# One joined key block ahead of the exponential in a windowed attention, with v above and v differences in its value product

## The edit

With a window of 128 keys, query row r of a tile sees of the key tile above only columns c > r, and of its own only c <= r, so that for every column just one of the two blocks holds a live score. VectorE now lays the two into one block of 128 columns with a minimum (the biased scores are held negated), ahead of the exponential (`join1`, two heads at a time, 16 calls a batch row). The exponential, the scaling and the transposes then work on 128 columns instead of 256; for the last tile on 128 instead of 192.

The value product becomes `P v_above + (P * mask) (v_own - v_above)`. GpSimd makes the differences `v_step` once a batch row (four of 512 columns) and a triangle mask once. ScalarE copies the transposed block of four heads out of PSUM in one instruction, and VectorE multiplies that copy by the mask into the second half of `pt`; before, both copied from PSUM, each its own half. The number of value products is the same. Tile 0, which has one key block, works as before.

The normalisation of tiles 0 to 2 (`norm_v`) moves from VectorE to GpSimd, right behind the reciprocal root; `vn` gets room for all tiles, in the place of `vn_lo`. The rounding `high_vn` and the remainder `low_vn` of these tiles move from within the ten steps to the time behind them.

```diff
+def slots1(g):
+    at = units1(g)[0][0] % SLOTS1
+    return slice(at, at + len(units1(g)))
...
         vn_lo = sb("vn_lo", [P, NT, DM], F32R, at + 4 * NT * DM)
+        vn = sb("vn", [P, NT, DM], F32, at + 4 * NT * DM)
...
-        vn = sb("vn", [P, 2, DM], F32, at + 8 * DM)
+        vn_last = sb("vn_last", [P, DM], F32, at + 8 * DM)
...
+        v_step = sb("v_minus_v_of_tile_above", [P, NT - 1, H, D], F32)
+        diag = sb("keys_up_to_query", [P, P], F32)
...
+        def joined1(b, g):
+            return (NG1 - 4) * b + g - 3
+        def columns1(g):
+            return 2 * P if G1[g][0] < NT - 1 else P
+        def t1_bank(g):
+            return 2 + (g % 2 if G1[g][0] == 0 else g // 2 % 2)
...
@@ -475,12 +495,24 @@
                         link(nc.gpsimd.memset(before[:, e, 0:e], 1.0))
                     nc.gpsimd.memset(rank[:], 0.0).then_inc(s_tab, 1)
+            nc.gpsimd.memset(diag[:], 1.0).then_inc(s_diag, 1)
+            pool.wait_ge(s_diag, 1)
+            nc.gpsimd.affine_select(out=diag[:], in_=diag[:], compare_op=ALU.is_ge, fill=0.0, base=0,
+                                    pattern=[[1, P]], channel_multiplier=-1).then_inc(s_diag, 1)
+            def v_steps(b, t):
+                pool.wait_ge(s_v_in[t - 1], 16 * (b + 1))
+                pool.wait_ge(s_v_in[t], 16 * (b + 1))
+                if t == NT - 1:
+                    pool.wait_ge(s_vz if b else s_vz0, b if b else 1)
+                nc.gpsimd.tensor_tensor(v_step[:, t - 1], v_in[:, t], v_in[:, t - 1], ALU.subtract).then_inc(s_vd, 1)
             def scale1(b, g):
-                i, w = G1[g][0], width1(ORDER1[G1[g][0]])
+                i = G1[g][0]
                 pool.wait_ge(s1_rc, NG1 * b + g + 1)
                 for u, h in units1(g):
-                    p = ring[:, u % SLOTS1, 0:w]
+                    p = ring[:, u % SLOTS1, 0:P]
                     last = nc.gpsimd.tensor_scalar(p, p, r1[:, i % 2, h:h + 1], 0.0, ALU.mult, ALU.add)
                 last.then_inc(s1_sd, 1)
@@ -498,32 +530,38 @@
                     nc.gpsimd.tensor_tensor(rstd[0:r, i % 2, :], veps[0:r, i % 2, :], neghalf[0:r, :],
                                             ALU.pow).then_inc(s1_rs, 1)
+                def norm_v(i):
+                    pool.wait_ge(s1_rs, NT * b + i + 1)
+                    nc.gpsimd.tensor_scalar(vn[:, ORDER1[i], :], v_sb[:, i % 2, :], mv[:, i % 2, 0:1], rstd[:, i % 2, :],
+                                            ALU.subtract, ALU.mult).then_inc(s1_vn, 1)
                 def low_vn(i, half):
                     qb, c = ORDER1[i], slice(DM // 2 * half, DM // 2 * (half + 1))
                     r = rows(qb)
                     pool.wait_ge(s1_vh, NT * b + i + 1)
-                    nc.gpsimd.tensor_tensor(vn_lo[0:r, qb, c], vn[0:r, i % 2, c], vn_hi[0:r, qb, c].bitcast(F32),
+                    nc.gpsimd.tensor_tensor(vn_lo[0:r, qb, c], vn[0:r, qb, c], vn_hi[0:r, qb, c].bitcast(F32),
                                             ALU.subtract).then_inc(s1_vl, 1)
                 for m in range(ND1):
                     for g in (2 * m + 3, 2 * m + 4):
                         if g < NG1:
                             scale1(b, g)
+                    if first and m % 2 and m // 2 + 1 < NT:
+                        v_steps(0, m // 2 + 1)
                     if first and m in TABLES_AT:
                         tables(TABLES_AT.index(m), 2 * m + 5)
                     for i in range(NT - 2):
                         if m == 2 * i + 4 + first:
                             rstd_of(i)
-                        if m == 2 * i + 6 + first:
-                            low_vn(i, 0)
-                            low_vn(i, 1)
+                            norm_v(i)
                 pool.wait_ge(s1_xl, NT * (b + 1))
                 nc.gpsimd.tensor_copy(xs[:, :, 0:LAST], x_hi[:, :, S - LAST:S])
                 nc.gpsimd.tensor_copy(xs[:, :, LAST:P], x_lo[:, :, S - LAST:S]).then_inc(s1_xs, 1)
-                rstd_of(NT - 2)
-                for i in range(NT - 3, NT - 1):
+                for i in range(NT - 1):
                     low_vn(i, 0)
                     low_vn(i, 1)
+                    if i == 0:
+                        rstd_of(NT - 2)
                 rstd_of(NT - 1)
                 for i in range(8):
...
@@ -566,11 +604,18 @@
                     by = wgt[:, i, e:e + 1] if qb < NT - 1 else wgt_last[:, e // 2:e // 2 + 1]
                     nc.gpsimd.tensor_scalar(p, p, r3[:, i % 2, e:e + 1], by, ALU.mult, ALU.mult).then_inc(s3_sd, 1)
-                for w in range(U3):
+                for w in range(2 * E):
                     scale3(w)
                 if more:
-                    for g in range(3):
-                        scale1(b + 1, g)
+                    for t in range(1, NT - 1):
+                        v_steps(b + 1, t)
+                for w in range(2 * E, U3):
+                    scale3(w)
+                if more:
+                    v_steps(b + 1, NT - 1)
+                    scale1(b + 1, 0)
+                    scale1(b + 1, 1)
+                    scale1(b + 1, 2)
             row(0, True, True)
...
@@ -582,10 +627,13 @@
         def _(act):
             def exp1(b, g):
-                i, w = G1[g][0], width1(ORDER1[G1[g][0]])
+                i = G1[g][0]
+                if i:
+                    act.wait_ge(s1_cb, joined1(b, g))
                 for u, h in units1(g):
-                    x = ring[:, u % SLOTS1, 0:w]
-                    act.wait_ge(s1_bi, U1 * b + u + 1)
+                    x = ring[:, u % SLOTS1, 0:P]
+                    if i == 0:
+                        act.wait_ge(s1_bi, U1 * b + u + 1)
                     nc.scalar.activation(x, x, ACT.Exp, bias=neg1[:, u % SLOTS1:u % SLOTS1 + 1], scale=-1.0,
                                          accum_out=sum1[:, i % 2, h:h + 1]).then_inc(s1_ex, 1)
...
@@ -622,13 +670,11 @@
             def row(b, first, more):
                 def copy_pt1(m):
-                    qb, hs = ORDER1[m // 2], G1[2 * m][1]
-                    act.wait_ge(s1_t, NG1 * b + 2 * m + 1)
+                    n = (1 if m < 2 else 2) * columns1(2 * m)
+                    act.wait_ge(s1_t, NG1 * b + 2 * m + (1 if m < 2 else 2))
                     if m:
-                        act.wait_ge(s1_pv, NG1 * b + 2 * m - 1)
-                    for r, c0, c1 in regions(qb, keys1(qb), len(hs)):
-                        last = nc.scalar.copy(pt[0:r, 0, c0:c1], bank[0:r, 2, c0:c1])
-                    last.then_inc(s1_h, 1)
+                        act.wait_ge(s1_pv, NG1 * b + 2 * m)
+                    nc.scalar.copy(pt[:, 0, 0:n], bank[:, t1_bank(2 * m), 0:n]).then_inc(s1_h, 1)
                 def high_x(i):
...
@@ -683,13 +730,11 @@
                     n = m - first
                     if n % 2 and 3 <= n < ND1 - 1:
                         relu_v((n - 3) // 2)
-                    if n % 2 and n >= 5:
-                        high_vn((n - 5) // 2)
                 high_x(NT - 1)
-                if first:
-                    high_vn(NT - 3)
                 for i in range(5):
                     relu_u(i)
+                    if i < 3:
+                        high_vn(i)
                     if i == 1:
                         relu_v(NT - 2)
...
@@ -858,6 +903,15 @@
                                                    scalar=3.0e38, op0=ALU.add, op1=ALU.min,
                                                    accum_out=neg1[:, u % SLOTS1:u % SLOTS1 + 1]).then_inc(s1_bi, 1)
+            def join1(b, g):
+                if g >= NG1 or G1[g][0] == 0:
+                    return
+                n = P if G1[g][0] < NT - 1 else LAST
+                dve.wait_ge(s1_bi, U1 * b + units1(g)[-1][0] + 1)
+                x = ring[:, slots1(g), :]
+                nc.vector.tensor_tensor(x[:, :, 0:n], x[:, :, 0:n], x[:, :, P:P + n], ALU.min).then_inc(s1_cb, 1)
             def reciprocal1(b, g):
...
@@ -916,13 +970,20 @@
             def row(b, first, more):
                 def copy_pt1_second(m):
-                    qb, hs = ORDER1[m // 2], G1[2 * m + 1][1]
-                    dve.wait_ge(s1_t, NG1 * b + 2 * m + 2)
+                    n = 2 * columns1(2 * m)
                     if m:
                         dve.wait_ge(s1_pv, NG1 * b + 2 * m)
-                    for r, c0, c1 in regions(qb, keys1(qb), len(hs)):
-                        last = nc.vector.tensor_copy(pt[0:r, 1, c0:c1], bank[0:r, 3, c0:c1])
-                    last.then_inc(s1_h2, 1)
+                    if m < 2:
+                        dve.wait_ge(s1_t, NG1 * b + 2 * m + 2)
+                        nc.vector.tensor_copy(pt[:, 0, 2 * P:4 * P], bank[:, 3, 0:2 * P]).then_inc(s1_h2, 1)
+                        return
+                    if m == 2 and first:
+                        dve.wait_ge(s_diag, 2)
+                    dve.wait_ge(s1_h, ND1 * b + m + 1)
+                    nc.vector.tensor_tensor(pt[:, 1, 0:n].rearrange("p (h r) -> p h r", h=4),
```

(83 more changed lines are left out.)

## The program it belongs to

```python
# first stage: q, k, v of (4, 8, 576, 64)
scores = scale * np.matmul(q, k.transpose(0, 1, 3, 2))
rel = pos[:, None] - pos[None, :]
bias = slopes[:, None, None] * (-np.abs(rel))[None, :, :]
mask = (rel >= 0) & (rel < 128)
scores = np.where(mask, scores + bias[None], -1000000000.0)
scores = scores - np.max(scores, axis=-1, keepdims=True)
attn = np.exp(scores)
attn = attn / (np.sum(attn, axis=-1, keepdims=True) + 1e-09)
x = np.matmul(attn, v)
# second stage
h = np.maximum(x @ w_in, 0.0); u, v = h[..., :512], h[..., 512:]
v_n = (v - mu) / np.sqrt(var + 1e-06)
gated = u * (np.einsum('ts,bsd->btd', w_spatial, v_n) + b_spatial[None, :, None])
...
```

## The kernel as it stood

| | before |
|---|---|
| time, median of 3 runs | 510.14 us (510.04 to 512.35) |
| the profiled execution | 509.63 us, span 507.8 us |
| PE busy | 492.6 us (97%) |
| PE weight load busy | 425.1 us (84%) |
| DVE busy | 301.7 us (59%) |
| ACT busy | 275.9 us (54%) |
| POOL busy | 200.4 us (39%) |
| chain that ended last | PE 74%, DVE 14%, ACT 5%, issue 3% |
| DMA | 28.51 MB, mean 56 GB/s |

### Profiler output for the unedited kernel

One profiled execution on the slowest core, in us unless ns is written; L12 is line 12 of the kernel. 1 busy time (PEld: TensorE's weight loads), 2 busy tenths in 40 slices (PEclk: granted clock), 3 DMA queues, 4 the chain that ended last, 5 costly groups with the idle time before them and its releaser, 6 DMA issues.

```text
span 507.8 us, 10924 instructions
## 1 busy us (share of the span) xinstructions
PE 492.6 (97%) x3981; PEld 425.1 (84%) x3981; DVE 301.7 (59%) x1124; ACT 275.9 (54%) x828; POOL 200.4 (39%) x376
## 2 busy tenths in 40 slices
PE   8899999999999999999999999999999999999997
PEld 5677998998776789999876789999876779999875
DVE  6986773566766743246766762246777664235683
ACT  6876472446577643245567754235567663235554
POOL 4665432212434533433334553251244454161331
PEclk9999999999999999999999999999999999999999
DMA  7948020013110240004111070002301000000111
GB/s 216 326 109 254 3 83 1 1 36 106 43 53 2 61 127 1 1 1 113 50 32 43 2 188 1 1 1 48 114 24 53 1 3 1 1 0 13 36 43 52
DMA packets 31785, 28.51 MB, mean 56 GB/s; under 512 B 5810, under 2 KB 24242, under 8 KB 31732
## 3 DMA queue, kind: packets, MB, share of 16 engines
q1 hardware_dynamic: 31732, 27.82, 18.8%
HBM read 20.74 MB, written 4.72 MB: 50 GB/s over the span
## 4 chain that ended last, share of the span: by engine, by line
PE 74%; DVE 14%; ACT 5%; issue 3%; POOL 2%; DMA 1%; SPq 0%; DVEq 0%; ACTq 0%; POOLq 0%
PE bank L1254 14%; PE bank L1255 13%; PE bank L1256 13%; PE bank L1241 7%; PE bank L1284 6%; PE bank L1324 5%; PE bank L1515 4%; PE bank L1493 4%; PE bank L1475 4%; ACT p L748 2%; DVE neg L1039 2%; DVE k_lo L1141 1%; PE bank L1260 1%; DVE ring L857 1%; DVE q L1136 1%
## 5 line engine op out<-in xcount | busy, mean ns | idle before, releaser
L484 POOL TENSOR_SCALAR ring<-ring,r 128x256 f32<-128x256 f32 (+2 forms) x144 | 67.9, 483 | 83.0 <-DVE r L868 82.6
L567 POOL TENSOR_SCALAR p<-p,r,wgt 128x128 f32<-128x128 f32 (+3 forms) x64 | 38.1, 607 | 97.6 <-DVE wgt_last L1085 42.4
L589 ACT ACTIVATE ring<-ring,neg 128x256 f32<-128x256 f32 (+2 forms) x144 | 67.9, 474 | 13.9 <-DVE neg L857 13.7
L748 ACT ACTIVATE p<-bank,neg 128x128 f32<-128x128 f32 (+4 forms) x72 | 39.1, 547 | 47.0 <-DVE neg L1039 46.9
L857 DVE CUSTOM_DVE_ANT_0 ring<-bank,bias 128x256 f32<-128x256 f32 (+1 forms) x128 | 43.9, 385 | 16.5 <-PE bank L1241 16.1
L532 POOL TENSOR_TENSOR g_lo<-uT,g_hi 128x288 fp32r<-128x288 f32 x32 | 27.2, 872 | 42.6 <-ACT g_hi L710 42.6
L1284 PE MATMUL bank<-ident,ring 128*128 128x128 f32 (+1 forms) x256 | 37.8, 282 | 4.7 <-POOL ring L484 4.7
L1241 PE MATMUL bank<-k,q 64*128 64x256 f32 (+2 forms) x320 | 38.7, 369 | 1.2 <-DVE neg L857 0.8
L1324 PEld LDWEIGHTS bank<-pt,v_in 128*64 128x64 f32 x576 | 28.2, 136 | 13.6 <-issue 11.3
L1284 PEld LDWEIGHTS bank<-ident,ring 128*128 128x128 f32 (+1 forms) x256 | 26.9, 138 | 14.8 <-POOL ring L484 7.7
L1254 PE MATMUL bank<-g_hi,w_c_hi 128*128 128x288 f32 x128 | 38.5, 301 | 0.6
(11 more groups left out here) (184 smaller groups left out, 1402.5 us busy)
## 6 DMA issues: line engine op xcount, KB each, us to landing
v_in<-v SPq DMA_DIRECT2D x16, 256.0 KB, 4.0
out<-o_sb SPq DMA_DIRECT2D x16, 256.0 KB, 2.0
q<-qT SPq DMA_DIRECT2D x15, 256.0 KB, 4.7
k<-kT SPq DMA_DIRECT2D x15, 256.0 KB, 5.7
w_in_raw<-w_in SPq DMA_DIRECT2D x4, 512.0 KB, 6.5
w_cat_raw<-wcat SPq DMA_DIRECT2D x1, 1544.0 KB, 7.8
w_spatial_raw<-wsT SPq DMA_DIRECT2D x1, 1152.0 KB, 9.9
k_hi<-k_hi SPq DMA_DIRECT2D x8, 144.0 KB, 2.5
```

Of the source, the lines that this page charges most:

```text
L484: last = nc.gpsimd.tensor_scalar(p, p, r1[:, i % 2, h:h + 1], 0.0, ALU.mult, ALU.add)
L567: nc.gpsimd.tensor_scalar(p, p, r3[:, i % 2, e:e + 1], by, ALU.mult, ALU.mult).then_inc(s3_sd, 1)
L589: nc.scalar.activation(x, x, ACT.Exp, bias=neg1[:, u % SLOTS1:u % SLOTS1 + 1], scale=-1.0, accum_out=sum1[:, i % 2, h:h + 1]).then_inc(s1_ ...
L748: nc.scalar.activation(p3[:, w % P3_SLOTS, 0:n], scored3(w), ACT.Exp, bias=neg3[:, w % 4:w % 4 + 1], scale=1.0, accum_out=sum3[:, i % 2, e ...
```

## On the chip

The kernel now needs 2.4% more time.

The changed kernel takes 522.82 us (median of 4 runs, 521.4 to 524.89) against 510.24 us before: ratio 1.024, 95% interval 1.0196 to 1.0284, 12.6 us slower. The prediction was 501.6 us, between 498 and 508 us.

The account below looks back on a forecast made before the run. TensorE was taken as the limit, busy 4.51 of 4.51 us in a four-head step. Sum: 12.0 (transposes) - 1 (later-row stalls) - 1.5 (first row) - 1 (GpSimd's differences) = 8.5 us gained, 501.6 us, between 498 and 508 us.

Parts of the forecast that it names:

- the terms for VectorE: Two steps together: VectorE from 7.0 to about 7.8 us against TensorE's 8.2; 1 us charged for later rows, 1.5 us for first.
- The failed step: Normalisation of tiles 0 to 2 moved to GpSimd: counted only as 0.6 us gone from VectorE's two steps.
- The gain on TensorE: 112 of 256 transposes go, 0.108 us each: 12.0 us off TensorE, 3.0 us a batch row, where TensorE sets the pace.
- VectorE in the first row: First batch row, where VectorE also splits the weights: only half of the 3 us gain counted, 1.5 us taken off.
- Each join of 256 columns: Two joins added to each VectorE step, taken as 0.35 us each, 0.7 us a step.
- GpSimd's differences of `v`: Four a batch row on GpSimd, about 1.5 us each, should fall in its idle time; 1 us charged.
- The multiplication that follows ScalarE's copy: VectorE's masked multiplication: costs about what the copy did (0.69 us), but follows ScalarE's copy instead of running beside it.
- all other stalls of the later rows: Three later batch rows: VectorE's work just fits beside TensorE's, so 1 us charged for stalls in all.
- The rival that was named: VectorE becomes the limit, a step takes 4.7 instead of 4.5 us, near 514 us; slower by over 0.5%: 0.07.

## Review

### Why the prediction was wrong

The forecast was 501.6 us, 8.5 us faster; measured were 522.82 us, 12.6 us slower. The main cause of the loss is one instruction that the sum left out: the normalisation of tiles 0 to 2, moved from VectorE to GpSimd. GpSimd takes 2.07 to 2.76 us for its subtraction and multiplication over 512 columns, VectorE 0.53 to 0.88 us (median 0.54 us). With this part alone put back on VectorE the changed kernel took 513.57 us instead of 522.82 us, 9.3 us less; with this part alone put into the kernel before, that kernel took 514.89 us, 5.3 us more. It is not the whole miss: with it out of the way the kernel was still 3.9 us slower than before, where 8.5 us faster was forecast, and that part lies in the terms for VectorE and for the differences of `v`, below.

The failed step. The prediction booked the move as 0.6 us that VectorE gets back, and gave GpSimd no price for it, neither a duration nor a wait; GpSimd's idle time is named only for the differences of `v`. But GpSimd's instructions run in order, and behind each normalisation stand scalings that the next transposes wait for. The profile of the changed kernel against that of the same kernel with the normalisation back on VectorE shows 1.1 us in each of the three later rows (3.3 us), 1.4 us in the first row and 1.4 us more of another wait there (2.0 us, of which 0.6 us stays without it), and about 3.4 us by TensorE's clock. The sum is 9.5 us, and the two profiled spans differ by 519.7 - 510.0 = 9.7 us. The clock was no term of the forecast either: before, the profile showed a mean of 0.999.

Why it is slow. With the subtraction replaced by a multiplication, everything else the same, the shortest call fell from 2.07 to 0.76 us and the kernel to 516.76 us. Most of the price is in that form of the instruction. The Trainium skill ("GPSIMD Engine Reference", 4.1 Engine selection) calls work with one input roughly line-rate on GpSimd; for two multiplications (0.76 us) the trace comes near it, for subtraction and multiplication (2.07 us against VectorE's 0.53 us) it doesn't agree. Part of the cost, 3.2 us, stayed with two multiplications, as one longer wait in the first row and the lower clock behind it; how much of that is the duration that is left and how much the place was not separated.

The gain on TensorE was right as far as it goes. It was forecast as 0.108 us for each of 112 transposes, 3.0 us a batch row. Two successive steps of a later row indeed fell from 9.03 to 8.26 us with TensorE never idle, and VectorE just fitted in (7.71 of 8.26 us busy, forecast 7.8 of 8.2). With the other costs taken away (normalisation on VectorE, masked multiplication freed of its wait, differences left out) the later rows took 116.9, 116.9 and 119.5 us instead of 119.3, 119.3 and 121.8 us: 2.3 to 2.5 us less of the 3.0 us.

VectorE in the first row was mis-sized. The prediction halved the gain there (1.5 us); with the normalisation put back on VectorE, the first row was still 6.2 us slower than before. In three of its steps, 13.7 us long before, VectorE was busy for 16.0 of 17.5 us, since it also splits the weights there; about 1.6 us of this is VectorE held up beside GpSimd (an estimate). With the joins left out as well the kernel took 506.46 us instead of 513.57 us, and 4.0 us of that came in the first row. Each join of 256 columns takes 0.42 us where 0.35 us were assumed, but the size of one is a small part: halving the gain was not enough for a row in which VectorE had been busy for 11.5 of 13.7 us already.

GpSimd's differences of `v` were priced at 1 us in all. Each takes 1.28 us (1.5 us was assumed), but they wait for the DMA of `v` and delay the scaling of the last tile in the second attention, and TensorE waits for the first of them in the first row. With them left out the kernel was 4.1 us faster (505.89 against 509.99 us). The multiplication that follows ScalarE's copy was charged with about 1 us together with all other stalls of the later rows; freed of that wait, the kernel was 3.6 us faster (509.99 against 513.57 us).

The rival that was named, VectorE's chain ahead of the biases making each step 4.7 us long, is not what happened in the later rows, whose steps got shorter. It is nearer to what happened in the first row, whose three steps took 5.3 to 6.5 us. That the kernel with the normalisation on VectorE took 513.57 us, close to the 514 us named for this rival, is a coincidence: the rival had every row slower.

These costs were taken away one after another and not from the same kernel, so they aren't to be added up: joins and multiplication load the same engine. With the normalisation on VectorE, the multiplication freed and the differences gone, the kernel is 3.8 us faster than before (ratio 0.9926), and not 12 us; a part of what is left is with the joins, which alone were worth 7.1 us. What the later place of the rounding and the remainder of `vn` is worth was not tried (the profile of the changed kernel has one wait of 1.0 us for ScalarE's `uT` among them that the kernel before lacks), nor was a masked multiplication that reads the transposed block in PSUM instead of ScalarE's copy.

### What to carry to other kernels

An instruction that moves to another engine is priced by a row of that engine with the same operation, not by its duration on the old one nor by the new engine's idle share; look at what stands behind it in that engine's order. Price a change batch row by batch row: the first row, with its weights to prepare, had no room on VectorE and stayed 6.2 us slower when the normalisation was back, while each later row gained about 1 us. Where a change may open a gap before TensorE, allow for a lower clock behind it: here two gaps of 3.4 us together cost about 3.4 us more by the clock (an estimate), though a third of 1.4 us cost none.

### What the runs showed of the hardware

- On GpSimd, one input of 128x512 f32 with two scalars a partition: subtraction and multiplication 2.07 us at least, two multiplications 0.76 us. On VectorE the first form takes 0.53 us at least.
- GpSimd and VectorE hold each other up. The normalisation with two multiplications takes 0.76 us alone and 1.39 us where VectorE's masked multiplication (0.68 us, both inputs in SBUF) runs beside it; with the subtraction 2.07 and 2.70 us. In the first row a masked multiplication took 1.25 us while GpSimd made a difference of `v`. The rows of GpSimd's timeline and of VectorE's, in the changed kernel:

```profile
16.60 1.26 POOL L508 TENSOR_TENSOR v_minus_v_of_tile_above<-v_in 128x512 f32<-128x512 f32 x1
17.16 1.25 DVE L983 TENSOR_TENSOR pt<-pt,keys_up_to_query 128x512 f32<-128x512 f32 x1 [0.66 <-ACT pt L677]
```

  The second ends 0.55 us after the first. The Trainium skill ("SBUF — State Buffer", Who interferes with whom) states that a VectorE instruction with two SBUF inputs contends with a GpSimd instruction that reads SBUF, and calls the contention an exclusive lock. The trace agrees in that either side gets longer, and both additions of this change to VectorE, the join and the masked multiplication, are of that kind, where the copy out of PSUM that it had before is not. With the normalisation back on VectorE, GpSimd's scaling of a head of 128 columns took 0.377 us as the median, but 0.476 us in the mean and 1.39 us at most; before, with 256 columns in most of them, the mean was 0.483 us. That all of this excess is such waiting is not shown.
- TensorE's granted clock fell to 0.52 and 0.57 of full speed for some 3.5 us after gaps of 1.4 and 2.0 us in the first row of the changed kernel, and stayed at 1.00 after a gap of 1.4 us earlier in that row and after gaps of 1.1 us in the later rows.
